# Attention output and own-token weights made by token, with scores and r stationary

### Which function is being tuned?

```python
def _attn_ref(r, k, v, w, u):
    B, H, S, D = r.shape                       # 4, 8, 768, 48
    state = np.zeros((B, H, D, D), dtype=np.float32)
    y = np.zeros_like(r)
    for t in range(S):
        kt, vt, rt = (k[:, :, t], v[:, :, t], r[:, :, t])
        cur = np.einsum('bhd,bhe->bhde', u[None] * kt, vt)
        y[:, :, t] = np.einsum('bhd,bhde->bhe', rt, state + cur)
        state = w[None, :, :, None] * state + np.einsum('bhd,bhe->bhde', kt, vt)
    return y

def reference(**kwargs):
    x = _attn_ref(r, k, v, w, u)               # -> (3072, 384), one row per token
    x = _moe_ref(x=x, **moe_kwargs)            # soft mixture of 8 experts, 32 slots
    return _moe2_ref(x=x, **moe2_kwargs)       # one expert per token, and a skip
```

### Which lines change?

r decayed (`rt`), the masked scores (`at`) and r times k (`rk`) become the stationary operand; v, the state and u move. y and the own-token weights then come out with tokens on the partitions, and the transposes back, ScalarE's copies of them and the padding of v, state and u go. x is finished two steps behind instead of three. `rt` gets a third buffer. The first mixture's weights are loaded in halves of 64 partitions instead of halves of columns: w1 in every second step, w2 from step 21 on. Constants of the mixtures are set by GpSimd instead of VectorE.

```diff
--- before.py
+++ after.py
...
-    VW = DM + HALF - D
-    SW = PAIRS * D + HALF - D
+    SW = PAIRS * D
...
-    u_pair = sb("u_pair", [P, PAIRS, UW])
+    u_pair = sb("u_pair", [P, PAIRS, HALVES])
...
-    rt = [sb(f"rt{i}", [P, PAIRS, C]) for i in range(2)]
+    rt = [rt_first] + [sb(f"rt{i}", [P, PAIRS, C]) for i in range(1, NRT)]
...
-        dt_ps = bank[DG][:, P:2 * P]
-        dn_ps = bank[DG][:, 2 * P:3 * P]
+        dn_ps = bank[XN][:, 0:H]
...
-        y_banks = ps[:, YT:YT + 2, 0:PAIRS // 2 * C]
+        y_heads = ps[:, YN:YN + HALVES, 0:PAIRS * D].rearrange("p h (q d) -> p h q d", d=D)
...
-            def load_first(n):
-
-                e, part_of = divmod(n, 4)
-                half = part_of % 2
-                if part_of < 2:
-                    cols = slice(half * KD * F // 2, (half + 1) * KD * F // 2)
-                    sp.dma_start(w1_first[:, e].rearrange("p k f -> p (k f)")[:, cols], w1v[e][:, cols]).then_inc(pre_in, 16)
+            def load_first(part, e, half):
+
+                rows = slice(half * HALF, (half + 1) * HALF)
+                if part == 1:
+                    sp.dma_start(w1_first[rows, e].rearrange("p k f -> p (k f)"), w1v[e][rows]).then_inc(pre_in, 16)
                 else:
-                    cols = slice(half * FH * DM, (half + 1) * FH * DM)
-                    sp.dma_start(w2_first[:, e].rearrange("p t d -> p (t d)")[:, cols], w2v[e][:, cols]).then_inc(pre_in, 16)
+                    sp.dma_start(w2_first[rows, e].rearrange("p t d -> p (t d)"), w2v[e][rows]).then_inc(pre_in, 16)
...
-                if taken < 4 * GE and n % 6 != 1:
-                    load_first(taken)
-                    taken += 1
+                if n >= 6 and n % 2 == 0 and n < 6 + 4 * GE:
+                    load_first(1, *divmod(n // 2 - 3, 2))
+                elif n > KVN:
+                    load_first(2, *divmod(n - KVN - 1, 2))
                 if n > NV:
                     load_v(n - 1)
             load_v(end - 1)
-            assert taken == 4 * GE, taken
+            for n in range(end - KVN - 1, 2 * GE):
+                load_first(2, *divmod(n, 2))
...
+            pool.wait_ge(y_done, NCHUNK * B - 1)
+            halves = ident[:].rearrange("p (r s) -> p r s", r=REP)
+            pool.memset(ones_row[:], 1.0).then_inc(consts, 1)
+            pool.wait_ge(consts, 1)
+            pool.memset(ones_col[:], 1.0).then_inc(consts, 1)
+            pool.tensor_tensor(sel[:], halves[:, 0], halves[:, 1], ALU.add).then_inc(consts, 1)
+            for e in range(E):
+                pool.memset(prio[:, e:e + 1], float(E - e)).then_inc(consts, 1)
...
+            for e in range(E):
+                pool.wait_ge(consts, E + 5 + 2 * e)
+                pool.memset(rank[:, e:e + 1], float(e - E)).then_inc(consts, 1)
+                pool.wait_ge(consts, E + 6 + 2 * e)
+                pool.memset(index[:, e:e + 1], float(e + 1)).then_inc(consts, 1)
...
-            def x_step(c, b, n, at=XN):
-
-                row = x[:, tile_of(c, b), 0:DM].rearrange("p (a o h d) -> p a o h d", o=2, h=HALVES, d=D)
-                y = bank[at].rearrange("p (a o h d) -> p a o h d", o=2, h=HALVES, d=HALF)
-                dve.wait_ge(xn_done, n + 1)
+            def x_step(c, b, n):
+
+                row = x[:, tile_of(c, b), 0:DM].rearrange("p (q h d) -> p h q d", h=HALVES, d=D)
+                dve.wait_ge(y_done, n + 1)
                 dve.wait_ge(dv_ready, n + 1)
-                dve.tensor_tensor(row[:, :, 0], row[:, :, 0], y[:, :, 0, :, 0:D], ALU.add)
-                dve.tensor_tensor(row[:, :, 1], row[:, :, 1], y[:, :, 1, ::-1, 0:D], ALU.add).then_inc(x_ready, 1)
+                dve.tensor_tensor(row, row, y_heads, ALU.add).then_inc(x_ready, 1)
...
-                if three := back(c, b, 3):
-                    x_step(*three)
                 if two := back(c, b, 2):
+                    own_step(*two)
+                    x_step(*two)
                     if has_kv(two[0]):
                         state_step(*two)
-                    own_step(*two)
...
-            def take_y(c, b, n, late):
-
-                act.wait_ge(y_done, n + 1)
-                if late:
-                    act.wait_ge(xn_done, n - 1)
-                act.activation(yt[b % 2][:].rearrange("p o a c -> p o (a c)"), y_banks, ACT.Copy).then_inc(yt_ready, 1)
...
-            def take_dt(c, b, n):
-
-                act.wait_ge(dt_done, n + 1)
-                if n >= 1:
-                    act.wait_ge(dn_done, n)
-                act.activation(dt[:], dt_ps, ACT.Copy).then_inc(dt_ready, 1)
...
             def y_of(q, h):
 
-                half = h if q % 2 == 0 else 1 - h
-                return bank[YT + q % 2][HALF * half:HALF * (half + 1), q // 2 * C:(q // 2 + 1) * C]
...
+                return bank[YN + h][:, q * D:(q + 1) * D]
+
+            def own_by_token(c, b, n):
 
                 pe.wait_ge(rk_ready, n + 1)
...
                 for q in range(PAIRS):
-                    last = pe.matmul(dt_ps[UW * q:UW * (q + 1)], u_pair[:, q, :], rk[:, q, :], start=True, stop=True,
-                                     skip_group_check=True)
-                last.then_inc(dt_done, 1)
-
-            def own_by_token(c, b, n, logits_of=None):
-
-                pe.wait_ge(dt_ready, n + 1)
-                if logits_of is not None:
-                    pe.wait_ge(lt_ready, logits_of + 1)
-                pe.transpose(dn_ps, dt[:], ident[:]).then_inc(dn_done, 1)
+                    last = pe.matmul(dn_ps[:, HALVES * q:HALVES * (q + 1)], rk[:, q, :], u_pair[:, q, :],
+                                     start=True, stop=True, skip_group_check=True)
+                last.then_inc(dn_done, 1)
...
+                pe.wait_ge(x_ready, n)
+                pe.wait_ge(state_ready, n - B + 1)
+                for q in range(PAIRS):
+                    for h in range(HALVES):
+                        rows = slice(HALF * h, HALF * h + D)
+                        last = pe.matmul(y_of(q, h), rt[n % NRT][rows, q, :], state[b][rows, q * D:(q + 1) * D],
+                                         start=(q == 0), stop=False, skip_group_check=True)
+                last.then_inc(rt_done, 1)
...
                 for q in range(PAIRS):
                     for h in range(HALVES):
                         v0 = (2 * q + h) * D
-                        last = pe.matmul(y_of(q, h), vn[b][:, v0:v0 + HALF],
-                                         at[i][:, h * PAIRS + q, :], start=(q < 2 and not with_state), stop=True, skip_group_check=True)
+                        last = pe.matmul(y_of(q, h), at[i][:, h * PAIRS + q, :], vn[b][:, v0:v0 + D],
+                                         start=(q == 0 and not with_state), stop=True, skip_group_check=True)
                 last.then_inc(y_done, 1)
...
             def step(c, b):
-                looped = c > 0
                 one = back(c, b, 1)
-                if one:
-                    from_state(*one)
                 score(c, b, c * B + b)
                 if one is None:
                     decay_by_token()
-                if three := back(c, b, 3):
-                    by_channel(*three)
-                if looped and b == 3:
+                if c > 0 and b == 2:
                     logits(c - 1)
+                if two := back(c, b, 2):
+                    by_channel(*two)
                 if one:
-                    own_by_channel(*one)
+                    own_by_token(*one)
+                    from_state(*one)
                     from_scores(*one)
                     if has_kv(one[0]):
                         keys_values(*one)
-                if two := back(c, b, 2):
-                    by_token(*two)
-                if one:
-                    own_by_token(*one, logits_of=c - 1 if looped and b == 3 else None)
```

More of the change, by code:

```diff
@@ L54, in build @@
     NF = 512
-    NRAW, NV, NN = 4, 4, 4
-    UW = P // PAIRS
+    NRAW, NV, NN, NRT = 4, 4, 4, 3
     KVN = (NCHUNK - 1) * B
@@ L59, in build @@
     AHEAD = HB - 1
+    N_CONSTS = 5 + 3 * E
     assert C == P and B == GE == REP == P // SLOTS and HALVES == 2
@@ L95, in build @@
     w128 = sb("w128", [P, PAIRS])
-    yt = [sb(f"yt{i}", [P, 2, PAIRS // 2, C]) for i in range(2)]
+    rt_first = sb("rt0", [P, PAIRS, C])
     xt = [sb(f"xt{b}", [P, KD, C]) for b in range(B)]
@@ L103, in build @@
     spot[0] = shared_end
-    vn = [sb(f"vn{i}", [P, VW]) for i in range(NV)]
+    vn = [sb(f"vn{i}", [P, DM]) for i in range(NV)]
     mask = sb("mask", [P, C])
-    dt = sb("dt", [P, C])
-    u_pair = sb("u_pair", [P, PAIRS, UW])
+    u_pair = sb("u_pair", [P, PAIRS, HALVES])
     w_sb = sb("w_sb", [P, PAIRS])
@@ L225, in build @@
         bank = [ps[:, i, :] for i in range(8)]
-        YT, XT, KV, XN, LT, DG = 2, 4, 5, 6, 7, 7
+        YN, XT, KV, XN, LT = 2, 4, 5, 6, 7
         u_zero, phi_in, wr_in, w_in, u_in = sem("u_zero"), sem("phi_in"), sem("wr_in"), sem("w_in"), sem("u_in")
@@ L236, in build @@
```

(137 more changed lines are left out.)

### Where does the old version spend its time?

How to read it: one execution, slowest core, us unless ns; L and a number is a source line. 1 busy time by engine, 2 the same in 40 slices (tenths; PEclk the granted TensorE clock), 3 DMA queues, 4 the chain that set the end, 5 groups by cost and what they waited for, 6 DMA issues and landing times.

```text
span 325.8 us, 8737 instructions
## 1 busy us (share of the span) xinstructions
PE 304.0 (93%) x3240; PEld 251.5 (77%) x3241; DVE 188.3 (58%) x442; ACT 82.9 (25%) x171; POOL 57.6 (18%) x54
## 2 busy tenths in 40 slices
PE   7699989899989999799999778999999999999995
PEld 7588867678877777565455657699999999999994
DVE  4889987868979797663222580643435353432533
ACT  1122312112212232231121460623122222222220
POOL 1786443535244430000000000000000000000000
PEclk9899999979999999999999876999999999999999
DMA  6999999999999959737910059900202010020202
GB/s 171 268 291 313 275 265 283 267 257 274 294 268 269 264 147 337 261 148 285 430 61 3 0 187 387 388 6 2 97 0 97 0 66 31 0 97 0 97 0 97
DMA packets 26367, 56.87 MB, mean 175 GB/s; under 512 B 4832, under 2 KB 17632, under 8 KB 25312
## 3 DMA queue, kind: packets, MB, share of 16 engines
q1 hardware_dynamic: 25440, 55.13, 55.6%
q10 hardware_dynamic: 896, 1.31, 1.4%
HBM read 46.99 MB, written 9.44 MB: 173 GB/s over the span
## 4 chain that ended last, share of the span: by engine, by line
PE 81%; DVE 9%; issue 5%; DMA 2%; SPq 1%; ACT 1%; DVEq 0%; ACTq 0%
PE ps L1326 10%; PE ps L1324 10%; PE ps L1325 10%; PE ps L1068 7%; PE ps L1012 7%; PE ps L1032 4%; PE ps L1091 4%; PE ps L1307 3%; PE ps L1220 3%; PE ps L1201 3%; PE ps L1099 3%; PE ps L1080 3%; PE ps L987 3%; PE ps L1044 2%; PE ps L1109 2%
## 5 line engine op out<-in xcount | busy, mean ns | idle before, releaser
L803 DVE SCALAR_TENSOR_TENSOR h_lo<-ps,h_hi 128x512 fp32r<-128x512 f32 x48 | 32.6, 690 | 64.4 <-ACT h_hi L959 64.4
L1326 PE MATMUL ps<-w_hi,h_lo 128*128 128x384 f32 x192 | 64.7, 337 | 0.0
L1325 PE MATMUL ps<-w_lo,h_hi 128*128 128x384 f32 x192 | 64.7, 337 | 0.0
L1324 PE MATMUL ps<-w_hi,h_hi 128*128 128x384 f32 x192 | 64.6, 336 | 0.0
L959 ACT ACTIVATE h_hi<-ps 128x512 fp32r<-128x512 f32 x48 | 28.1, 598 | 79.9 <-PE ps L1307 75.0
L528 POOL TENSOR_TENSOR kt<-raw,dec_k 128x512 f32<-128x512 f32 x24 | 33.2, 1385 | 59.3 <-DMA raw<-rT 48.8
L1325 PEld LDWEIGHTS ps<-w_lo,h_hi 128*128 128x128 f32 x192 | 36.0, 188 | 1.6
L1324 PEld LDWEIGHTS ps<-w_hi,h_hi 128*128 128x128 f32 x192 | 36.0, 188 | 1.0 <-issue 0.2
L1326 PEld LDWEIGHTS ps<-w_hi,h_lo 128*128 128x128 f32 x192 | 36.1, 188 | 0.0
L1012 PE MATMUL ps<-rt,kt 48*128 48x128 f32 x384 | 29.3, 289 | 3.1 <-issue 1.8
L627 DVE TENSOR_TENSOR at<-ps,mask 128x1024 f32<-128x1024 f32 x24 | 29.1, 1213 | 2.1 <-PE ps L1012 2.1
(11 more groups left out here) (175 smaller groups left out, 367.8 us busy)
## 6 DMA issues: line engine op xcount, KB each, us to landing
w_first<-w1a SPq DMA_DIRECT2D x8, 768.0 KB, 10.3
w_first<-w2a SPq DMA_DIRECT2D x8, 768.0 KB, 10.3
a_slot<-w1a SPq DMA_DIRECT2D x4, 1536.0 KB, 6.9
x_slot<-w2a SPq DMA_DIRECT2D x3, 1536.0 KB, 10.7
out<-x SPq DMA_DIRECT2D x1, 4608.0 KB, 18.0
out<-x SPq DMA_DIRECT2D x24, 192.0 KB, 1.9
kn<-k_nat SPq DMA_DIRECT2D x20, 192.0 KB, 7.8
raw<-kT SPq DMA_DIRECT2D x40, 96.0 KB, 5.6
```

The source lines that it names most:

```text
L803: dve.scalar_tensor_tensor(out=h_lo[f % HB][:], in0=bank[4 + f % HB], scalar=0.0, in1=h_hi[f % HB][:].bitcast(F32), op0=ALU.max, op1=ALU.s ...
L1324: pe.matmul(bank[t][:, 0:DM], hh, w2_hi[:, f, :], start=(f == 0), stop=False)
L1325: pe.matmul(bank[t][:, 0:DM], hh, w2_lo[:, f, :], start=False, stop=False)
L1326: last = pe.matmul(bank[t][:, 0:DM], hl, w2_hi[:, f, :], start=False, stop=(f == FT - 1))
```

### How long did it take before?

| | us |
|---|---|
| median of 3 runs | 333.19 (332.98 to 333.25) |
| the profiled execution | 327.62 |
| span of the profiled execution | 325.8 |
| TensorE busy in the span | 304.0 (93%) |
| VectorE / ScalarE / GpSimd busy | 188.3 / 82.9 / 57.6 |
| VectorE busy from 74 to 94 us | 17.27 of 20.00 |
| mean granted TensorE clock (a share of full speed) | 0.967 |

### Did it help?

The edit cost 36.3% of the run time.

The kernel after takes 452.94 us (450.43 to 457.21, 10 runs), the kernel before 333.22 us (328.96 to 338.32, 10 runs): 1.363 times as long, 95% interval 1.355 to 1.371. The prediction had the side, but not the size: 120 us more, where 15 were forecast.

The account below looks back on a forecast made before the run. TensorE, packed in the attention and paced by weight loads, was taken as the bound: 16 us for sixteen steps, about 2 for the last four, less about 3 for the tail, so 333.2 + 15 = 348 us, range 338 to 357.

Parts of the forecast that it names:

- the unspoken one: Attention sum: all durations were taken at full clock and carried over to the new mix; the prediction gave it no size.
- the loads of the stationary operand set the pace: Swapped attention products: weight loads, not moving columns, set the time; scores product 2.0 us instead of 1.09, own-token 1.1 instead of 0.42.
- The price of a record with 128x128 weights and little moving: Swapped attention products: 0.115 us per record, from six records with 32 moving columns taking 0.85 us.
- The state's product as slow as the scores: Attention, product with the state: 48x128 weights like the scores, so 1.16 us instead of 0.67.
- A step of 6.1 us with the state, the keys and the values: Attention, TensorE: +1.4 us on 4.7 gives 6.1 us against 5.13; sixteen such steps add 16 us.
- Nothing for the first four steps: Attention start: the first four steps, without a state, add nothing.
- 2 us for the last four: Attention end: the last four steps, without keys and values, add about 2 us.
- A tail shorter by 3 us: After the attention: a lag of two steps and constants on GpSimd return about 3 us.
- The rival: Attention: loads hide better, TensorE about 4.0 us, VectorE sets steps of about 4.8, kernel about 324 us; faster: chance 0.13.

### Why was the prediction wrong?

The kernel went from 333.2 to 452.9 us. The forecast was 348, with a range of 338 to 357.

The main cause: TensorE's granted clock was 0.50 through nearly the whole attention, 1.2 GHz instead of 2.4, although TensorE was busy 20.0 of 20.0 us. With the same loads of stationary data in the same order, but with v and u padded up to 128 moving columns and the state to up to 128, the clock was 1.00 and the kernel took 350.65 us. It is called the padded kernel below. So 102 of the 120 us went with the half clock. The other 18 or so (the padded kernel takes 1.049 times the time before, 1.041 to 1.058) are what the rest of the change costs at full clock, after all that it saves: mostly the wider stationary operands.

The step that failed is the unspoken one: every duration of the sum was taken at full clock, and the prediction carried this clock over to a new mix of matmuls without a word. It held that the loads of the stationary operand set the pace, so few moving columns looked merely useless. The clock went with them. It was not the pause at the start: with extra matmuls that held the clock at 1.00 up to the first swapped product the kernel still took 449.8 us, and the clock fell in the second step of the new mix. Nor is a record with 128x128 weights slow as such: 0.22 us is its price at half clock, 0.115 us at full clock. What about the surplus columns keeps the clock up (the columns multiplied, the results written) no run separates.

The trace of the kernel before held a sign of it, behind the attention: a group of 24 records with 128x128 weights and only 10 moving columns, and the clock (the number before the last two) from 183 us on.

```profile
181.09 2.84 PE L1256 MATMUL ps<-so,c 128*128 128x10 f32 x24
```

```profile
183.00:184.00 1.00, 1.00 (x10) 1.00 (x10) 0.03 (x1) 0.00 (x0) 0.00 (x0) 1.00 0.00 0
185.00:186.00 1.00, 0.87 (x2) 0.31 (x2) 0.91 (x3) 1.00 (x4) 0.00 (x0) 0.50 0.00 0
```

The weight loads were in flight without a break from 182 to 184 us, and a microsecond later the clock was at 0.50. Short pauses of TensorE stand near it too, so it is a hint and no proof.

The Trainium skill, "TensorE: Matmul & The Clock Gate", section "What's actually happening", says that the clock follows how busy TensorE has lately been. By that rule, read as the busy share of a profile, the clock should have stayed up here; the trace does not agree, with a busy share of 100% at a clock of 0.50. The measurement decides: the busy share of a profile does not tell whether the clock holds.

The other steps, one by one:

- The price of a record with 128x128 weights and little moving, 0.115 us. Right. At full clock the product with the scores took 1.96 us with 48 moving columns (in the run that started with extra matmuls) and 2.05 with 128 (in the padded kernel), where 2.0 was forecast; the own-token product took 1.02 and 1.06, where 1.1 was forecast. The Trainium skill, "TensorE: Matmul & The Clock Gate", section "LDWEIGHTS (loading the stationary operand)", gives columns divided by 1.2 as nanoseconds, 107 for 128 columns. At full clock the traces come near it, with 115; at half clock they do not: (3.65 - 0.40)/15 = 0.217 us a record.
- The state's product as slow as the scores, with their 48x128 weights: 1.16 us. Right at full clock: 1.10.
- A step of 6.1 us with the state, the keys and the values, against a mean of 5.13 before. Right at full clock for the step: 6.07. In the kernel after such a step took 10.8 us, and the mean of all was 10.07. The comparison was off, though, as it set a step of one kind against the mean of all. Over the sixteen steps that have all products, with the logits and the waits in them, it was 5.41 us before and 6.27 in the padded kernel, which makes 13.8 us and not 16.
- Nothing for the first four steps, which have no state, and 2 us for the last four. Too low, without a reason given for the nothing: in the padded kernel the part with the first four grew by 4.0 us, and the last two periods between scores alone by 3.1. Together the last group of scores starts 20.6 us later than before, where the forecast had 18. That the sum came near is in part luck, as its terms were off in opposite directions.
- A tail shorter by 3 us. Wrong. From the last group of scores to the sum of the first mixture's parts it is 21.8 us in the padded kernel and 21.9 before. In the kernel after it is 30.5, as the half clock reaches into it.
- The rival: TensorE relieved, and VectorE the next bound at about 324 us. It did not occur, at either clock. TensorE was busy 20.0 of 20 us from 94 to 114 us in both kernels, VectorE 7.4 in the kernel after and 14.1 in the padded one.

The stage times come from one execution of each kernel. That of the kernel before took 327.6 us, against a median of 333.2, so growth read between the profiles can be a few us too large.

The new order and shape of the first mixture's weight loads was not tried alone. In the kernel after TensorE waited for no transfer from 14 to 240 us, with a DMA share of 0.33 to 0.60 in stretches of 20 us from 34 to 194 us. In the padded kernel the part from the sum of the first mixture's parts to the end is 2 us longer than before; 1.5 of them are the group with 10 moving columns shown above, which took 4.32 us there, as the clock fell within it. A small effect of the loads stays open. So does why the clock returns now and then in the kernel after.

### What carries over to other kernels?

Durations read at one granted clock hold only while the clock holds. Where a change alters what TensorE streams, above all where it makes the moving side much narrower than the stationary one, as here, state the clock as a term of its own and price the sum at 0.50 as well: here it was 102 of 120 us. A high busy share is no sign that the clock is up.

Making the output in the right layout saves transposes, but each product is then paced by its 128-column weights; here 0.7 us of transposes a step went and 2.0 us came, at full clock. Even padded, the change loses: 350.7 us against 333.2. If such products are wanted all the same, try padding their moving side: at full clock the product with the scores took 1.96 us with 48 moving columns and 1.95 to 2.05 with 128, the own-token one 0.95 to 1.05 with 2 and 1.06 with 128.

### What did the runs show of the hardware that was not expected?

- The granted clock stayed at 0.50 with TensorE busy in every microsecond (20.00 of 20.00) and weight loads in flight 18.7 of 20 us, and in the run that began the new mix at 1.00 it fell to 0.50 within about 8 us of unbroken work. More multiplication of data that nobody reads raised it to 1.00 and made the kernel 102 us faster.
- The half clock slows weight loads as it does matmuls: sixteen records with 128x128 weights took 3.65 us at 0.50 and 2.05 us at 1.00.
- One product with 128 instead of 48 moving columns (v padded) brought the clock to 0.91 to 1.00 between 34 and 134 us and the kernel to 359.9 us; one added matmul of 512 moving columns in each step brought it only to 0.59 to 0.84 in the same time and the kernel to 446.5 us.
